# An activation gate written as max(h, min(q*q, 1)), with the square on ScalarE

### What does this kernel compute?

```python
X = np.fft.fft(np.fft.fft(x, axis=1), axis=2).real       # (2, 3008, 256), then (6016, 256)

h = X @ w_in1                                            # (6016, 2048)
g = where(h >= 1, h, where(h <= -1, 0, (h + 1)**2 / 4))
x = g @ w_out1                                           # (6016, 256)

h2 = x @ w_in2
out = maximum(0.01 * h2, h2) @ w_out2                    # (6016, 256)
```

### What was edited?

The gate becomes max(h, min(q*q, 1)). ScalarE gets one more instruction for each unit, a Square in place on the buffer of q, placed after the high split of the unit before; the first of VectorE's two gate instructions is gone, and the second takes min and max in place of min and multiply, and waits for the square. In slots 0 to 18 the two instructions that put h together (`halves`) move ahead of the low split; from slot 19 on they stay where they were.

```diff
@@ -119,7 +119,7 @@
         x1_hi_done, x1_lo_done = sem("x1_hi_done"), sem("x1_lo_done")
         r_done, r_out, xm_in, e_done = sem("r_done"), sem("r_out"), sem("xm_in"), sem("e_done")
         eo_done, h1_done, a1_done = sem("eo_done"), sem("h1_done"), sem("a1_done")
-        top_done, g1_done, leak_done, g2_done = sem("top_done"), sem("g1_done"), sem("leak_done"), sem("g2_done")
+        q1_done, g1_done, leak_done, g2_done = sem("q1_done"), sem("g1_done"), sem("leak_done"), sem("g2_done")
         g1_hi_done, g1_lo_done, b1_done = sem("g1_hi_done"), sem("g1_lo_done"), sem("b1_done")
         y1_hi_done, y1_lo_done = sem("y1_hi_done"), sem("y1_lo_done")
         a2_done, g2_hi_done, g2_lo_done, b2_done = (sem("a2_done"), sem("g2_hi_done"), sem("g2_lo_done"),
@@ -701,7 +701,12 @@
                     act.wait_ge(g1_done, m - 1 + FB * j)
                 w = cols2(m)
                 nc.scalar.activation(a1[m % 2][:, 0:w], h1[m % 4][:, 0:w], ACT.Relu, bias=half[:],
-                                     scale=0.5).then_inc(a1_done, 1)
+                                     scale=0.5).then_inc(q1_done, 1)
+
+            def square(m, j):
+                w = cols2(m)
+                act.wait_ge(q1_done, m + 1 + FB * j)
+                nc.scalar.activation(a1[m % 2][:, 0:w], a1[m % 2][:, 0:w], ACT.Square).then_inc(a1_done, 1)
 
             def leaky(n2, j):
 
@@ -725,6 +730,8 @@
                     upper(m, j)
                 if 0 <= l < UNITS:
                     split_g1(l, j)
+                if 0 <= m < UNITS:
+                    square(m, j)
                 if g % FB == 0 and 0 < g < UNITS:
                     split_x1(g // FB + j, False)
                 if g % FB == 4 and g >= LAG_B2 + FB:
@@ -837,6 +844,13 @@
                 nc.vector.tensor_tensor(g2[n2 % 2][:, 0:w], h2_bank(n2)[:, 0:w], g2[n2 % 2][:, 0:w],
                                         ALU.max).then_inc(g2_done, 1)
 
+            def halves(n, j):
+                h, e, p0 = h1[n % 4], e_full[n % 2], ROWS - cols2(n)
+                dve.wait_ge(e_done, n + 1 + FB * j)
+                nc.vector.tensor_tensor(h[:, 0:PAIRS], e[:], eo_bank(n)[:, PAIRS:ROWS], ALU.add)
+                nc.vector.tensor_tensor(h[:, ROWS - 1 - p0:PAIRS - 1:-1], e[:, p0:PAIRS],
+                                        eo_bank(n)[:, PAIRS + p0:ROWS], ALU.subtract).then_inc(h1_done, 1)
+
             def split_g2(n2):
                 w = cols2(n2)
                 if n2 == UNITS - FB:
@@ -849,7 +863,7 @@
             def slot(g, j):
 
                 n, m, l, n2 = g - 1, g - 2, g - LAG_B1, g - LAG_A2
-                h, f = h1[n % 4], n % FB
+                f = n % FB
                 if 0 <= n < UNITS:
                     if f == 0:
                         dve.wait_ge(xm_in, 16 * (n // FB) + 16 + 16 * j)
@@ -858,11 +872,8 @@
                     dve.wait_ge(eo_done, n + 1 + FB * j)
                     nc.vector.scalar_tensor_tensor(e_full[n % 2][:], xm[:], w1m[:, f:f + 1], eo_bank(n)[:, 0:PAIRS],
                                                    ALU.mult, ALU.add).then_inc(e_done, 1)
-                if 0 <= m < UNITS:
-                    dve.wait_ge(a1_done, m + 1 + FB * j)
-                    w = cols2(m)
-                    nc.vector.tensor_tensor(h1[m % 4][:, 0:w], h1[m % 4][:, 0:w], a1[m % 2][:, 0:w],
-                                            ALU.max).then_inc(top_done, 1)
+                if 0 <= n < UNITS and g < LAG_A2:
+                    halves(n, j)
                 if 0 <= l < UNITS:
                     split_g1(l, j)
                 if g % FB == 0 and 0 < g < UNITS:
@@ -875,21 +886,17 @@
                     r = 4 if tile < TILES - 1 else 3
                     nc.vector.tensor_copy(y_out[:, 2:r, :].rearrange("p r d -> p (r d)"),
                                           p_y2[1][:, 0:(r - 2) * D]).then_inc(y2_dve, 1)
-                if 0 <= n < UNITS:
-                    dve.wait_ge(e_done, n + 1 + FB * j)
-                    nc.vector.tensor_tensor(h[:, 0:PAIRS], e_full[n % 2][:], eo_bank(n)[:, PAIRS:ROWS], ALU.add)
-                    p0 = ROWS - cols2(n)
-                    nc.vector.tensor_tensor(h[:, ROWS - 1 - p0:PAIRS - 1:-1], e_full[n % 2][:, p0:PAIRS],
-                                            eo_bank(n)[:, PAIRS + p0:ROWS], ALU.subtract).then_inc(h1_done, 1)
+                if 0 <= n < UNITS and g >= LAG_A2:
+                    halves(n, j)
                 if 0 <= n2 < UNITS:
                     maximum(n2, j)
                     if n2 >= UNITS - FB:
                         split_g2(n2)
                 if 0 <= m < UNITS:
-                    dve.wait_ge(top_done, m + 1 + FB * j)
+                    dve.wait_ge(a1_done, m + 1 + FB * j)
                     w = cols2(m)
                     nc.vector.scalar_tensor_tensor(h1[m % 4][:, 0:w], a1[m % 2][:, 0:w], 1.0, h1[m % 4][:, 0:w],
-                                                   ALU.min, ALU.mult).then_inc(g1_done, 1)
+                                                   ALU.min, ALU.max).then_inc(g1_done, 1)
                 if g % FB == 2 and FB < g < UNITS + FB:
                     tile = g // FB - 1
                     for d in range(2):
```

### What does the profiler show before the change?

One profiled execution on the slowest core, in us unless ns is written; L12 is line 12 of the kernel. 1 busy time (PEld: TensorE's weight loads), 2 busy tenths in 40 slices (PEclk: granted clock), 3 DMA queues, 4 the chain that ended last, 5 costly groups with the idle time before them and its releaser, 6 DMA issues.

```text
span 1028.7 us, 17737 instructions
## 1 busy us (share of the span) xinstructions
PE 1006.0 (98%) x6008; PEld 881.2 (86%) x6008; DVE 779.4 (76%) x1502; ACT 512.9 (50%) x920; POOL 231.6 (23%) x184
## 2 busy tenths in 40 slices
PE   7799899999999999999999999999999999999997
PEld 3576788888888888888888888888888888889997
DVE  1599788877877877877887787787787787787654
ACT  4365555544544544544544554554454454454443
POOL 1000122222222222222222222222222222223210
PEclk9799999999999999999999999999999999999999
DMA  9852210200200010010020010020020020010000
GB/s 277 259 167 72 87 63 6 52 2 1 45 12 0 18 38 0 5 51 0 5 51 0 5 51 0 5 51 0 5 51 0 4 52 0 0 25 1 2 21 16
DMA packets 25099, 38.62 MB, mean 38 GB/s; under 512 B 3327, under 2 KB 16522, under 8 KB 25070
## 3 DMA queue, kind: packets, MB, share of 16 engines
q1 hardware_dynamic: 25070, 38.25, 13.3%
HBM read 25.76 MB, written 12.47 MB: 37 GB/s over the span
## 4 chain that ended last, share of the span: by engine, by line
PE 96%; DVE 2%; DMA 1%; ACT 1%; issue 0%; SPq 0%; ACTq 0%
PE p_h L417 25%; PE p_y2a L417 14%; PE p_y2b L417 14%; PE p_eo L417 13%; PE p_y1a L417 13%; PE p_y1b L417 13%; PE p_so L417 2%; PE p_se L417 1%; DMA wo_raw<-w_out 0%; DMA x_raw<-x 0%; DVE g_lo L831 0%; DVE h L864 0%; ACT s L642 0%; DVE h L891 0%; SPq L265 0%
## 5 line engine op out<-in xcount | busy, mean ns | idle before, releaser
L395 POOL TENSOR_TENSOR g_lo<-g,g_hi 128x512 fp32r<-128x512 f32 x176 | 227.8, 1294 | 756.5 <-DVE g_lo L831 754.5
L712 ACT ACTIVATE g<-p_h 128x512 f32<-128x512 f32 (+1 forms) x184 | 109.1, 593 | 260.2 <-PE p_h L417 260.2
L859 DVE SCALAR_TENSOR_TENSOR e_full<-xm,w1m,p_eo 128x256 f32<-128x256 f32 x183 | 87.9, 480 | 180.9 <-PE p_eo L417 180.6
L719 ACT CAST g_hi<-g 128x512 fp32r<-128x512 f32 (+1 forms) x192 | 117.6, 613 | 181.7 <-DVE g L837 181.7
L891 DVE SCALAR_TENSOR_TENSOR h<-a,h 128x512 f32<-128x512 f32 (+1 forms) x192 | 157.1, 818 | 0.0
L417 PE MATMUL p_h<-y_hi,wi_hi 128*128 128x512 f32 (+1 forms) x368 | 144.1, 392 | 0.8 <-ACT y_hi L745 0.8
L703 ACT ACTIVATE a<-h,half 128x512 f32<-128x512 f32 (+1 forms) x192 | 136.9, 713 | 15.7 <-DVE h L882 15.7
L417 PE MATMUL p_h<-y_hi,wi_lo 128*128 128x512 f32 (+1 forms) x368 | 143.7, 390 | 0.0
L417 PE MATMUL p_h<-y_lo,wi_hi 128*128 128x512 f32 (+1 forms) x368 | 142.4, 392 | 0.0
L837 DVE TENSOR_TENSOR g<-p_h,g 128x512 f32<-128x512 f32 (+1 forms) x184 | 124.9, 679 | 8.7 <-ACT g L712 7.8
L864 DVE TENSOR_TENSOR h<-h,a 128x512 f32<-128x512 f32 (+1 forms) x192 | 129.7, 675 | 1.8 <-ACT a L703 1.8
(11 more groups left out here) (119 smaller groups left out, 2120.7 us busy)
## 6 DMA issues: line engine op xcount, KB each, us to landing
stage_scratch<-s SPq DMA_DIRECT2D x16, 384.0 KB, 4.5
z<-stage_scratch SPq DMA_DIRECT2D x24, 256.0 KB, 3.4
out<-y_out SPq DMA_DIRECT2D x46, 128.0 KB, 2.3
x_raw<-x SPq DMA_DIRECT2D x16, 320.0 KB
tw<-twid SPq DMA_DIRECT2D x24, 128.0 KB, 3.3
wi_raw<-w_in SPq DMA_DIRECT2D x4, 512.0 KB, 6.0
wo_raw<-w_out SPq DMA_DIRECT2D x4, 512.0 KB, 8.9
wraw<-w_in SPq DMA_DIRECT2D x4, 512.0 KB, 4.2
```

The lines of the kernel that those rows point to most:

```text
L395: nc.gpsimd.tensor_tensor(g2_lo[l2 % 2][:, 0:w], g2[l2 % 2][:, 0:w], f32(g2_hi[l2 % 2][:, 0:w]), ALU.subtract).then_inc(g2_lo_done, 1)
L712: nc.scalar.mul(g2[n2 % 2][:, 0:w], h2_bank(n2)[:, 0:w], 0.01).then_inc(leak_done, 1)
L719: nc.scalar.copy(g2_hi[n2 % 2][:, 0:w], g2[n2 % 2][:, 0:w]).then_inc(g2_hi_done, 1)
L859: nc.vector.scalar_tensor_tensor(e_full[n % 2][:], xm[:], w1m[:, f:f + 1], eo_bank(n)[:, 0:PAIRS], ALU.mult, ALU.add).then_inc(e_done, 1)
```

### How long did it take before?

| | before |
| --- | --- |
| median of 3 executions (lowest to highest) | 1028.73 us (1028.61 to 1030.07) |
| profiled execution, its own time | 1030.49 us |
| its span in the trace | 1028.7 us |
| TensorE matmul busy | 1006.0 us (98%) |
| VectorE busy | 779.4 us (76%) |
| ScalarE busy | 512.9 us (50%) |
| GpSimd busy | 231.6 us (23%) |
| mean granted TensorE clock (share of full speed) | 0.988 |

### Did it help?

Change in run time: -0.37%.

| | before | after |
| --- | --- | --- |
| median of 10 executions each, one chip | 1030.39 us | 1026.24 us |
| ratio after to before, 95% interval | | 0.9963 [0.9954, 0.9972] |
| profiled execution, its own time / span | 1030.49 / 1028.7 us | 1025.83 / 1024.0 us |
| TensorE matmul / VectorE / ScalarE busy | 1006.0 / 779.4 / 512.9 us | 1002.7 / 655.9 / 612.6 us |
| mean granted TensorE clock of the profiled execution | 0.988 | 0.992 |

The kernel became faster by 0.37% (0.28 to 0.46%), some 3.8 us. Executions of one kernel differ in their mean granted clock, and their times with it: of 30 executions of the kernel before on one chip, the ten at 0.988 have a median of 1031.35 us, the eighteen at 0.992 one of 1028.57 us. The profiled pair (0.988 and 0.992) therefore lies 4.7 us apart, a little more than the medians.

A forecast was written before the change was run, and what follows sets the result against it. TensorE was taken to bound the steady part, VectorE the fill's end. Gains of 1.5 + 1.3 + 0.3 = 3.1 us, less a little for new waits, gave 2.7 us: 1026.0 us, range 1024.4 to 1028.5 us.

The forecast's parts named there:

- The steady part is worth nothing: From 200 to 950 us TensorE is busy all 750 us, so 130 us less of VectorE buys nothing there.
- 468 us for ScalarE: ScalarE's busy time in the 750 us of the steady part with the square added, still well below TensorE.
- 1.5 us from the first wait: Second tile's start, 80 to 100 us: VectorE reaches the low split early, 1.5 of TensorE's 1.77 us idle come back.
- 1.3 us from the clock behind it: After the second tile's stall: clock 0.91 over 20 us loses at most 1.8 us; 1.3 us come back.
- 0.3 us from the wait for h: Later 2.4 us wait for h: one maximum in its chain, but ScalarE becomes the limit, so 0.3 us gained.
- The second fall of the clock: Clock dip behind the wait for h, 0.96 over 40 us: said to stay, so no gain counted.
- 0.4 us less for new waits: A little taken off the 3.1 us sum for new waits, leaving 2.7 us.
- the 713 ns of q: Assumed time of each ScalarE square, equal to the q activation, 137 us in all.
- The rival: In the fill the square delays high splits half a microsecond in some six slots: 1031.5 us; slower by over 0.2%: 0.10.

### Why was the prediction right, and which of its terms were off?

The forecast was 1026.0 us, 2.7 us less than the 1028.73 us then known; measured were 1026.24 us, against 1030.39 us for the kernel before in the same comparison, a gain of 3.8 us by the ratio 0.9963. So the direction, the place and the mechanism held, and the size came out above the forecast. That the time itself came within 0.3 us is in part luck, as the last paragraph of this section shows.

**Main cause.** At the start of the second tile TensorE waits until the new input is split into a high part, by ScalarE, and a low part, by VectorE. VectorE was the last to finish there: 19.0 of 20 us busy, with one maximum of 675 ns in each slot of the fill (slots 0 to 18, in which the second block has no work yet). Taking seven of these 192 maxima away, those of slots 12 to 18, gives the whole gain (0.9966 [0.9953, 0.9979]). Taking away those of the ten slots ahead of them gives none (0.9995 [0.9985, 1.0004]), and moving the halves of h forward alone gives none (1.0006 [0.9994, 1.0017]). TensorE goes on with the second tile 1.32 us earlier. Counted from the last matmuls of the Fourier stage ahead of it, it takes 13.52 us in place of 14.79, and 13.52 or 13.53 in every kernel without those maxima. TensorE also keeps its full clock behind its two waits, which it had not done in the profiled execution of before.

**The steady part is worth nothing: right.** The forecast said that 130 us less of VectorE buys nothing there, because TensorE is busy all 750 us. With the new gate in the first 17 units alone the kernel took 1026.41 us (0.9968 of the kernel before), as with it everywhere (1026.24 us, 0.9963). The forecast's 468 us for ScalarE in that stretch would be 479 by its own 713 ns for the 150 units there; 451 were measured.

**1.5 us from the first wait: right, measured 1.32 us.** The forecast said that VectorE, with a maximum less in each slot, reaches the second tile's split early. There the wait for the high split went from 0.7 to 0.2 us, that for the low split from 1.1 to 0.6, and TensorE arrived 0.3 us earlier.

**1.3 us from the clock behind it: right, measured 1.54 us** in the profiled pair. The forecast said that the lower clock (0.91 over 20 us) follows the wait and goes with it. The same matmuls took 8.07 in place of 9.61 us. That this follows from TensorE's idle time was tested by filling the waits of the kernel before with matmuls of no use: the clock then stood at 1.00 in both places, and the kernel was 0.15% faster (0.06 to 0.24%) with VectorE's work unchanged. The Trainium skill, page "TensorE: Matmul & The Clock Gate", section "What's actually happening", says that a clock gate passes half or all of the pulses, set by how busy TensorE has been recently. The rows here agree on the two levels, 0.85 against 0.47 us for two matmuls of 512 columns.

**0.3 us from the wait for h: right, measured 0.22 us,** and for the reason given, that ScalarE becomes the limit there. This is TensorE's wait at slot 19, where the second block begins, for the input h of the gate. In the kernel after, the chain to that wait runs over ScalarE (two output splits, two copies, q, the high split of the gate), and VectorE stands idle 0.30 us for that high split before its low split. The maximum taken from VectorE there only moved the limit to ScalarE. Where the old gate stands again behind the fill, the wait is 2.4 us as before.

**The second fall of the clock was said to stay: wrong, 1.40 us.** This is the term that was mis-sized. The wait of 2.4 us shrank only to 2.1, and yet the matmuls behind it ran at full speed in the profiled execution after (7.26 in place of 8.66 us). The forecast took a fall as fixed by its wait. The runs show that it is not: with the new gate in the first 17 units alone the wait for h stayed at 2.4 us and the clock at 1.00 behind it, and with it in seven units the same wait of 2.4 us was followed by half speed (0.96 from 100 to 140 us). With the halves moved alone TensorE idled 2.76 us from 80 to 100 us and kept its clock there. Over executions the fall becomes rarer: 19 of 47 executions of the kernel before stand at a mean clock of 0.988, and none of the 33 of the four kernels that have the new gate in slots 12 to 18, of which eight stand at 0.990 and the rest at 0.992 to 0.994. What decides in a single execution whether the clock falls stays open.

**0.4 us less for new waits: not found.** The forecast took this off its sum of 3.1 us. The square was put at the 713 ns of q; it takes 621 ns. The page "ScalarE: Activation LUTs" of the Trainium skill, section "What ACT_TABLE_LOAD costs", gives 186 ns + 0.833 ns per element with immediate scale and bias and 280 ns + 0.833 with a bias pointer, an estimate of 613 and 707 ns at 512 elements; the measured means agree within 10 ns, but they take in 13 narrower blocks each; at 512 elements alone the trace has 628 and 720 ns, 15 and 13 above the estimate. q has such a pointer and the square has none. The rival, that ScalarE would come late in the fill and the kernel take 1031.5 us, did not come about: ScalarE is busy 16.9 of 20 us from 80 to 100 us. It was close, though. Without the early halves the chain to the second tile's split runs over the square and ScalarE's high split, and TensorE waits 0.6 us for that in place of 0.2. The wait for the low split is shorter by as much, so no time is lost.

How much of the 3.8 us is wait and how much is clock can't be given to better than about a microsecond: the profiled pair has 1.5 us of waits and 2.9 us of clock, but its execution of before was one with both falls of the clock. In the eight traces the executions at a mean clock of 0.988 show both falls, those at 0.990 and 0.991 one, those at 0.992 none. At a like mean clock of 0.992 the medians are 1028.57 us before and 1026.17 us after, 2.4 us apart; in one comparison on one chip, the new gate without the early halves had 1026.22 us at 0.992 against the 1028.57. The traces show 1.5 us of that in the two waits, and the rest stays open. Here lies the luck in the forecast. It read a clock loss of 1.3 us from a trace with both falls (1030.49 us) and took it off a median of 1028.73 us, the time of executions that by the figures above most likely had no fall and so no such loss to win back. Its waits alone (1.5 + 0.3, less 0.4) gave 1.4 us, a microsecond less than the 2.4 found. The two errors, 1.3 us too much and 1.0 too little, nearly cancel.

### What carries over to other kernels?

An engine that is busy 76% of the span may set the time in a few microseconds of it: ahead of one wait the chain ran over VectorE for some 12 us (83.5 to 95.8 us), and seven instructions out of 192 were worth the whole change, the rest nothing that could be measured. So the work to take away is found by following the chain back from each wait of the engine that sets the time, and the size of the gain is that wait plus what the clock loses behind it. That loss is read over many executions, for a single trace may hold a fall that most executions don't have. And two traces are compared from a mark that both share, just ahead of the wait: one kernel went on 0.3 us later than another here and had lost nothing at the wait, for it was 0.3 us late before.

### What did the runs show of the hardware?

A short wait of TensorE can cost more afterwards: 1.8 and 3.1 us of idle time were followed by matmuls at half speed that cost 1.5 and 1.4 us, and the fall came in some executions of the same kernel and not in others.

VectorE's last gate instruction took 818 ns in the mean in the kernel before and 678 in the kernel after. It is not the operation (min and multiply before, min and max after): from 200 to 940 us in the kernel before, it took 0.68 us where it began after GpSimd's low split had ended, and 0.88 to 0.98 us, once 1.22, where it began while that split was still running. In all those 128 cases it ended 0.54 to 0.56 us behind the end of the split, whether it had begun 0.32 or 0.67 us ahead of that end: in the trace it looks as if it waited for the split. In the kernel after it mostly begins just behind the end of that split. VectorE's maximum of the second block, which in the kernel before mostly runs wholly inside the split, takes 0.68 or 0.69 us all the same. The effect lies off the chain that sets the time: with the old gate back in the steady part the instruction takes 818 ns again, and the kernel is as fast as with the whole change.
